# Attention by head in 64-wide tiles of the matrix array, a filled last token chunk, products of zeros ahead of the weights, and new orders

### What does this kernel compute?

```
q_s = exp(q - max_d q);  q_s = q_s / (sum_d q_s + 1e-9)          # over the head width
k_s = exp(k - max_s k);  k_s = k_s / (sum_s k_s + 1e-9)          # over the tokens
kv  = einsum('bhsd,bhse->bhde', k_s, v)                          # 64 x 64 for each batch and head
x   = einsum('bhsd,bhde->bhse', q_s, kv)                         # 2304 x 512
y   = ((x @ w1) * (x @ w2)) @ w3 @ w_out                         # 512 -> 1024 -> 1024 -> 512
out = sum over 4 experts e of p_e * (relu(y @ u1_e) @ u2_e)      # 512 -> 1024 -> 512
```

### What does the change do?

Six things change together.

1. `kv` computes one head at a time: for each pair and token chunk two matmuls with 64 columns of weights and 64 moving columns, one to the lower and one to the upper half of the PSUM partitions. `kv_scale` is one DVE operation over 128 partitions, to `kvs`, and the block of zeros is gone.
2. `attend(i, j)` takes four heads: four matmuls (eight where the block straddles two batches) of a 64x64 weight tile, from the lower or upper 64 rows to the lower or upper 64 partitions of one of two banks. It takes two ring banks at once, and `x_ready` counts both at its end. The order of the heads in `x` changes by it, and the host orders the rows of w1 and w2 to match.
3. The last token chunk is treated as 128 rows. Its transposes read 64 columns of the next pair (or zeros at the very end), and rows 64 to 127 of that chunk of `vb` are zeros, set by DVE at the start.
4. PE begins with 20 float32 products of a 128x128 tile of zeros with itself, to a ring bank that nothing uses then.
5. The lists of all engines get a new order.
6. The list of transfers does too: keys(0) goes ahead of w3 piece 2, queries(0) and values(0) behind it, and the later keys and queries move ahead of w3 pieces and of the pieces of w1 and w2.

```diff
     for c in range(CHUNKS):
-        rows = P if c < FULL else REST
-        last = nc.tensor.matmul(KV_BANK[:, gp * P:(gp + 1) * P], kx[0:rows, c, gp * P:(gp + 1) * P],
-                                vb[b % 2][0:rows, c, gp * P:(gp + 1) * P], start=c == 0, stop=c == CHUNKS - 1)
+        for s in range(2):
+            head = slice(gp * P + s * D, gp * P + (s + 1) * D)
+            last = nc.tensor.matmul(KV_BANK[s * D:(s + 1) * D, gp * D:(gp + 1) * D], kx[:, c, head],
+                                    vb[b % 2][:, c, head], start=c == 0, stop=c == CHUNKS - 1)
...
-            def attend(i, c0, c1):
+            def attend(i, j):
+
                 pe.wait_ge(kv_scaled, spans(i)[-1][0] + 1)
-                for c in range(c0, c1):
-                    pe.wait_ge(qt_copied, PAIRS * i + c + 1)
-                    pe.wait_ge(*ring_released(2 * PAIRS * i + PAIRS + c - 3))
-                    for b, o, e in spans(i):
-                        last = nc.tensor.matmul(x_bank(i, c)[:, o:e], kvbd[b % 2][:, c, :], qT[i % 2][:, c, o:e],
-                                                start=True, stop=True)
-                    last.then_inc(x_ready, 1)
+                pe.wait_ge(qt_copied, PAIRS * i + 2 * j + 2)
+                for s in range(2):
+                    pe.wait_ge(*ring_released(2 * PAIRS * i + PAIRS + 2 * j + s - 3))
+                for b, o, e in spans(i):
+                    for t in range(2):
+                        for s in range(2):
+                            last = nc.tensor.matmul(x_bank(i, 2 * j + s)[t * D:(t + 1) * D, o:e],
+                                                    kvs[b % 2][s * D:(s + 1) * D, 2 * j + t, :],
+                                                    qT[i % 2][s * D:(s + 1) * D, 2 * j + t, o:e], start=True, stop=True)
+                            if t == 1 and e == TB:
+                                last.then_inc(x_ready, 1)
...
+            pe.wait_ge(warm_zeroed, 1)
+            for _ in range(WARM):
+                nc.tensor.matmul(RING[2][:, 0:P], warm[:], warm[:], start=True, stop=True)
             pe.wait_ge(ident_ready, 1)
+            pe.wait_ge(rest_zeroed, 4)
             w_part(0, 0, 3)
             w_part(1, 0, 2)
             w_part(0, 3, 4)
             w_part(1, 2, 4)
-            w_part(2, 0, 4)
-            w_part(3, 0, 4)
+            w_part(2, 0, 2)
             key_transpose(0, 0, 2)
-            w_part(4, 0, 1)
+            w_part(2, 2, 3)
             key_transpose(0, 2, 4)
-            w_part(4, 1, 2)
+            w_part(2, 3, 4)
             key_transpose(0, 4, 5)
-            w_part(4, 2, 3)
             kv(0, 0, 4)
...
```

```diff
-            key_transpose(3, 1, 2)
-            attend(2, 3, 4)
-            key_transpose(3, 2, 3)
-            query_transpose(3, 0, 2)
-            key_transpose(3, 3, 5)
-            query_transpose(3, 2, 4)
-            attend(3, 0, 1)
-            kv(3, 0, 4)
-            attend(3, 1, 4)
+            kv(2, 2, 4)
+            key_transpose(3, 1, 2)
+            query_transpose(3, 1, 4)
+            key_transpose(3, 2, 3)
+            attend(3, 0)
+            key_transpose(3, 3, 5)
+            attend(3, 1)
+            query_transpose(4, 0, 1)
+            kv(3, 0, 2)
+            query_transpose(4, 1, 4)
+            kv(3, 2, 4)
```

More of the change, by code:

```diff
@@ L501, in _ @@
             w3t_part(2)
+            exp_k(0)
             w_rows(1)
+            key_rows(0, 0)
+            exp_q(0)
+            key_rows(0, 2)
             w3t_part(3)
-            exp_k(0)
+            key_rows(0, 4)
             w_rows(2)
+            q_transposed(0, 0, 3)
             w3t_part(4)
-            exp_q(0)
+            exp_q(1)
+            q_transposed(0, 3, 4)
+            x_part(0, 0, 2)
+            exp_k(1)
             w_rows(3)
-            key_rows(0, 0)
+            x_part(0, 2, 4)
@@ L510, in _ @@
             w3t_part(5)
[L511 to L514, removed]
+            q_transposed(1, 0, 2)
+            key_rows(1, 0)
+            exp_q(2)
+            q_transposed(1, 2, 4)
+            key_rows(1, 2)
             w_rows(4)
             w3t_part(6)
-            q_transposed(0, 0, 3)
+            key_rows(1, 4)
+            exp_k(2)
             w_rows(5)
-            q_transposed(0, 3, 4)
-            key_rows(1, 0)
-            x_part(0, 0, 2)
@@ L522, in _ @@
-            key_rows(1, 2)
             w3t_part(7)
[L524 to L528, removed]
             exp_q(3)
+            x_part(1, 0, 2)
             w_rows(6)
-            q_transposed(1, 0, 4)
-            x_part(1, 0, 3)
+            x_part(1, 2, 4)
+            q_transposed(2, 0, 1)
+            key_rows(2, 0)
             exp_k(3)
-            key_rows(2, 0)
-            x_part(1, 3, 4)
             key_rows(2, 2)
+            q_transposed(2, 1, 4)
@@ L537, in _ @@
+            exp_q(4)
+            x_part(2, 0, 2)
+            key_rows(2, 4)
             w_rows(7)
-            key_rows(2, 4)
-            q_transposed(2, 0, 3)
-            exp_q(4)
+            x_part(2, 2, 4)
+            q_transposed(3, 0, 1)
             key_rows(3, 0)
-            q_transposed(2, 3, 4)
-            x_part(2, 0, 4)
+            q_transposed(3, 1, 4)
             key_rows(3, 2)
-            q_transposed(3, 0, 2)
+            x_part(3, 0, 2)
+            exp_q(5)
+            x_part(3, 2, 4)
@@ L546, in _ @@
+            q_transposed(4, 0, 1)
             key_rows(3, 4)
[L547 to L550, removed]
+            q_transposed(4, 1, 4)
             copy_a(0, 0)
-            q_transposed(4, 0, 3)
+            x_part(4, 0, 2)
             act.wait_ge(kv_ready, B)
@@ L762, in _ @@
             w_out(3)
+            key_max(0)
             w_rows(0)
-            key_max(0)
             w3t_part(2)
+            query_max(0)
             w_rows(1)
+            key_rows(0, 1)
+            key_rows(0, 3)
+            query_sum(0)
+            query_max(1)
             w3t_part(3)
-            query_max(0)
-            w_rows(2)
-            w3t_part(4)
-            query_sum(0)
-            w_rows(3)
-            key_rows(0, 1)
-            query_max(1)
-            key_rows(0, 3)
@@ L776, in _ @@
-            w3t_part(5)
-            key_max(1)
-            query_sum(1)
             key_sum(0)
             kv_scale(0)
+            w_rows(2)
+            key_max(1)
+            w3t_part(4)
+            query_sum(1)
+            x_part(0, 0, 2)
+            query_max(2)
+            w_rows(3)
+            x_part(0, 2, 4)
+            key_rows(1, 1)
+            w3t_part(5)
+            key_max(2)
+            query_sum(2)
+            query_max(3)
+            key_rows(1, 3)
             w_rows(4)
```

211 lines of the change are left out of this document (100 added, 111 removed).

### What did one profiled run look like?

How to read it: one execution, slowest core, us unless ns; L and a number is a source line. 1 busy time by engine, 2 the same in 40 slices (tenths; PEclk the granted TensorE clock), 3 DMA queues, 4 the chain that set the end, 5 groups by cost and what they waited for, 6 DMA issues and landing times.

```text
span 1175.2 us, 15731 instructions
## 1 busy us (share of the span) xinstructions
PE 1152.9 (98%) x6040; PEld 1062.1 (90%) x6040; DVE 586.4 (50%) x877; ACT 291.1 (25%) x588; POOL 285.1 (24%) x352
## 2 busy tenths in 40 slices
PE   6999999999999989999999999999999999999998
PEld 4878999999999978999998999999998999999997
DVE  5786422212121675555555555555555555555555
ACT  4464412112121232221112222221211222222211
POOL 0465100000002222242232422422323224224210
PEclk9999999999999989999999999999999999999999
DMA  6652200000000100010100100100001001001012
GB/s 257 241 211 81 90 1 1 0 0 0 0 0 0 36 0 19 18 37 0 36 18 18 36 18 18 36 5 31 20 15 36 18 18 36 18 18 36 1 54 108
DMA packets 12588, 46.55 MB, mean 40 GB/s; under 512 B 1552, under 2 KB 1552, under 8 KB 11536
## 3 DMA queue, kind: packets, MB, share of 16 engines
q1 hardware_dynamic: 12560, 46.18, 10.9%
HBM read 41.46 MB, written 4.72 MB: 39 GB/s over the span
## 4 chain that ended last, share of the span: by engine, by line
PE 93%; DVE 4%; ACT 2%; issue 1%; DMA 0%; POOL 0%; SPq 0%; DVEq 0%
PE b_ring L1019 9%; PE b_ring L1020 9%; PE b_ring L1018 9%; PE b_w L1018 7%; PE b_w L1020 7%; PE b_w L1019 7%; PE b_kv L1020 5%; PE b_kv L1019 5%; PE b_kv L1018 5%; PE b_w3t L1018 5%; PE b_w3t L1019 5%; PE b_w3t L1020 5%; PE b_kmax L1018 4%; PE b_kmax L1020 4%; PE b_kmax L1019 4%; PE b_kv L1063 1%
## 5 line engine op out<-in xcount | busy, mean ns | idle before, releaser
L979 DVE SCALAR_TENSOR_TENSOR acc<-b_ring,pg,acc 128x512 f32<-128x512 f32 x180 | 135.1, 751 | 109.5 <-PE b_ring L1020 109.5
L1019 PE MATMUL b_ring<-u,hT 128*128 128x512 f32 x384 | 149.7, 390 | 0.0
L1020 PE MATMUL b_ring<-u,hT 128*128 128x512 f32 x384 | 149.6, 389 | 0.0
L1018 PE MATMUL b_ring<-u,hT 128*128 128x512 f32 x384 | 149.4, 389 | 0.0
L595 ACT ACTIVATE hT<-b_w 128x384 fp32r<-128x384 f32 x72 | 35.4, 492 | 449.5 <-DVE b_w L957 445.3
L380 POOL TENSOR_SCALAR uf<-stage 128x256 fp32r<-128x256 f32 x48 | 19.6, 408 | 332.7 <-PE b_w L1020 216.7
L979 DVE SCALAR_TENSOR_TENSOR acc<-b_kv,pg,acc 128x512 f32<-128x512 f32 x90 | 67.5, 751 | 59.7 <-PE b_kv L1020 59.6
L1019 PEld LDWEIGHTS b_ring<-u,hT 128*128 128x128 f32 x384 | 72.1, 188 | 15.6
L1018 PEld LDWEIGHTS b_ring<-u,hT 128*128 128x128 f32 x384 | 72.1, 188 | 15.4
L1020 PEld LDWEIGHTS b_ring<-u,hT 128*128 128x128 f32 x384 | 72.1, 188 | 15.1
L1020 PE MATMUL b_kv<-u,hT 128*128 128x512 f32 x192 | 75.5, 393 | 0.0
(11 more groups left out here) (182 smaller groups left out, 2751.5 us busy)
## 6 DMA issues: line engine op xcount, KB each, us to landing
stage<-in_exp_w SPq DMA_DIRECT2D x32, 512.0 KB, 3.3
kT<-in_k SPq DMA_DIRECT2D x4, 1152.0 KB, 7.9
qb<-in_q SPq DMA_DIRECT2D x6, 768.0 KB, 5.2
out<-acc SPq DMA_DIRECT2D x18, 256.0 KB, 2.0
stage<-in_moe_w3t SPq DMA_DIRECT2D x8, 512.0 KB, 4.7
vb<-in_v SPq DMA_DIRECT2D x4, 1024.0 KB, 6.4
stage<-in_moe_w SPq DMA_DIRECT2D x8, 512.0 KB, 3.7
wraw<-in_moe_w_out SPq DMA_DIRECT2D x4, 512.0 KB, 6.3
```

What stands on the lines that cost most here:

```text
L979: nc.vector.scalar_tensor_tensor(acc[:, tile, :], O_BANK[t % TT], scale, acc[:, tile, :], ALU.mult, ALU.add).then_inc(acc_added, 1)
L1018: nc.tensor.matmul(ps, w_hi_, x_hi_, start=start, stop=False, skip_group_check=onto)
L1019: nc.tensor.matmul(ps, w_hi_, x_lo_, start=False, stop=False, skip_group_check=onto)
L1020: return nc.tensor.matmul(ps, w_lo_, x_hi_, start=False, stop=stop, skip_group_check=onto)
```

### How long did it take before?

| | us |
|---|---|
| median of three runs | 1175.49 |
| the profiled execution's own time | 1177.04 |
| its span, first to last instruction | 1175.2 |
| PE busy | 1152.9 (98%) |
| weight loads (PEld) busy | 1062.1 (90%) |
| DVE busy | 586.4 (50%) |
| ACT busy | 291.1 (25%) |
| POOL busy | 285.1 (24%) |

### What was expected?

PE was taken to bound the kernel. Start -6.5, kv -4.5, attend +5.4 and orders +2.7 sum to -2.9 us, taking the profiled 1177.04 to 1174.1, or 1172.6 by the median; range 1160 to 1184.

### What happened to the run time?

The edit saved 1.2% of the run time.

Four runs of the changed kernel have a median of 1160.46 us (1160.11 to 1160.84); the kernel before, beside it, 1175.16. The ratio is 0.9876, 95% interval 0.9861 to 0.9891: 14.7 us faster. The forecast was 1172.6, with a range of 1160 to 1184. The time lies inside it by 0.46 us only, at the lower edge, where the rival "tiles run together" stood with 1165 "down to 1158".

What follows compares the result with a forecast made beforehand.

Steps and rivals of the forecast that it cites:

- tiles run together: Rival: an attend's four tiles run side by side, 0.85 us a call: 1165, or 1158 if kv's halves pair; chance 0.28.
- start: PE's first weight products: zeros raise the clock early and key_max(0) ahead closes the gap, -6.5 us (2.8 + 2.1 + 1.6).
- kv: fill and half width: Four kv on PE, each 4.6 us instead of 5.91, less 0.7 for cuts: -4.5 us, bounds -13.4 and +13.
- attend: Twelve attend calls on PE, 1.8 us each (1.65 over two batches), tiles partly overlapping: +5.4 us, bounds -5.4 and +18.
- orders (PE's waits): New engine lists: PE waits in five places, 4.0 us against 1.3 before: +2.7 us, 0 to +8.
- 5T: End of an attend's eight passes, T = 0.325 us each, if products start in program order: 1.62 us.
- the lower bound of 0.85: Time of one attend call if its four tiles run together, 2T + 0.2 us.
- the rule of the Trainium skill named in the prediction: For attend: packed tiles span one matmul plus some 4 ns for each tile, so a call is two passes long.
- the bound of 2.2: Time in us of one kv's 80 passes of 64 columns if the two column halves ran side by side.
- The rule that spoke against the change: Trainium skill on kv: weight loads overlap products in flight only when the row group differs; by it kv gets +13.
- The 2.8 of the slow beginning: PE's first 48 products take 13.65 us where 10.9 would do at the fast clock; 2.8 us lost.
- supply becomes the bound: Rival: ACT's long entries lie where PE wants copies, waits are 8 us instead of 4: 1177; chance 0.08.

Runs made afterwards that it cites:

- 3: Kernel before plus the 20 products of zeros, key_max(0) ahead on DVE and keys(0) ahead in the transfers: 1170.93 us, ratio 0.9957.
- experiment 4: Kernel before with the last token chunk filled to 128 rows, kv and attend still at full width: 1171.95 us, ratio 0.9966.
- 5: Changed kernel with kv back at full width, one matmul of 128 columns for each pair and chunk: 1166.11 us, ratio 0.9921.
- 6: Changed kernel with attend back at full width, block-diagonal matrix and one matmul for each pair of heads: 1164.16 us, ratio 0.9905.
- experiment 9: Changed kernel with kv and attend both back at full width, all else as changed: 1169.46 us, ratio 0.9945.
- experiment 7: Changed kernel with an attend's four products reordered so that neighbours share rows and bank: 1160.47 us, ratio 0.9872.
- experiment 1: Kernel before with only the 20 products of zeros added at PE's start: 1174.33 us, ratio 0.9988.
- experiment 11: Changed kernel with the key-denominator epsilon added by a reduction and five entries moved in the DVE and ACT lists: 1160.93 us, ratio 0.9872.

### Why was the prediction right in its range and wrong in its middle?

The terms of the sum, with what the two profiles show of each, and with what the runs gave (differences of medians):

| | forecast | by the profiles | by the runs | from experiment |
|---|---|---|---|---|
| start | -6.5 | -6.3 | -4.2 | 3 |
| kv: fill and half width | -4.5 | -13.4 | -8.9 | 4 and 5 |
| attend | +5.4 | -5.6 | -3.7 | 6 |
| orders (PE's waits) | +2.7 | +5.1 | +1.8 | 9, less 3 and 4 |
| between groups | none | +3.1 | in the others | |
| sum | -2.9 | -17.1 | -15.0 | measured in all: -14.7 |

My terms for kv and attend were PE time, and that for the orders was waits, so each compares with the column of the profiles. The runs charge to kv and attend the waits that came with them. In the column of the runs, the orders are what is left when 1169.46 is set against 1175.16 - 4.2 - 3.2 = 1167.7. It takes for granted that start and fill add up, which they need not: in experiment 4 the fill lost 1.2 us to the clock. It also prices the orders at full width; by head they weren't priced.

**attend was the step that failed**, by 11.0 us of PE time (9.1 by the medians). I wrote: "The two passes of one matmul use the same tile and can't overlap. If products start in program order", then the call ends at 5T. The first half fits: second passes start 0.34 us after first ones. The second doesn't: the four tiles start their first passes together, though each kernel instruction holds both passes, and the second passes follow together. A call is 2T and 0.15, 0.80 us, next to the lower bound of 0.85, and experiment 7 shows that the order of tiles is no condition. It is the rule of the Trainium skill named in the prediction, and the trace agrees. I had set a model of my own against it, on a row that shows no tiles at all. The rows didn't exclude either end, and then the lower one deserved more than 0.28.

**kv was mis-sized**, by 8.9 us of PE time (4.4 by the medians). The fill was right (4.44 by its own arithmetic, 4.37 measured). The error is the step "the load alone fills the 0.11 us of a full pass, and half of the columns is half of that": two 64-column passes take 0.062, not 0.11. The column halves nearly pair, as the bound of 2.2 had it. The rule that spoke against the change, that loads overlap products only where the row group differs, the trace contradicts: all 80 loads use all rows, and a kv takes 2.49 us.

**The start was too large**, by 2.3 us. What each piece does is as written: the zeros, no gap, 20.05 for w_part(2). But I took 1.6 us of lost clock from an execution in which it was lost, and turned the sum into a median by taking off another 1.6: the same time, twice. Without it the start is -4.9 against -4.2. The 2.8 of the slow beginning came from that one execution too. In it 13 of the first distances between starts are 0.39 us or more; in the profiles of `key_max(0)` ahead alone, of experiment 4 and of the changed kernel without zeros there are 8, 10 and 10. In those a slow beginning costs 1.6 to 2.2 us against one with zeros, and the zeros were worth 2.0.

**The orders were wrong in size**: PE's waits grew by 5.1 us and not by 2.7. Those for kv(0), attend(2, 0) and kv(3, 0, 2) are where I had put them (0.7, 0.6 and 1.4, for 0.7, 1.3 and 1.7), but that for kv(0) has another cause than the one I gave, since ACT stood idle before the copy. For the rest I had 0.3 in two places; there were 1.3 for `kvs`, 1.1 ahead of kv(2, 0, 2) and 0.7 for `qb`. The first comes from operations that I had costed at nothing, since PE has other work between a kv and its attend. That work lasted until 35.12, 3.8 us from the end of kv(0); held twice, DVE had `kvs` only at 36.40.

**What the sum left out** is the 3.1 us between groups: I had 0.2 or 0.3 for getting in and out of a shape in kv and attend, and nothing for the transposes beside them.

**The range held by luck**, by 0.46 us. Two large errors, in attend and kv, have the same sign, and the waits (+2.4), the changes between groups (+3.1) and the start (+2.3, by the runs) went the other way: 1172.6 - 11.0 - 8.9 + 2.4 + 3.1 + 2.3 = 1160.5. What happened is the rival "tiles run together" with kv's halves paired, and there my arithmetic was off: with -8.8 for kv, half of it given to waits, 1165 goes down to 1160.7, not to 1158; 1160.46 was measured. (By its own terms, 2.2 or 8.9 for a kv, 0.3 for the shape and 0.7 for the cuts, the bounds of kv are -12.9 and +13.9, not -13.4 and +13.) The rival "supply becomes the bound" gave 8 us of waits; there were 6.6, and they cost less than what the tiles gave.

### What carries over to other kernels?

In this kernel blocks of 64x64 or 128x64 on the array cost about what the occupied part of it says, in float32 too, so a block-diagonal product or a product of which half is thrown away is worth cutting into tiles. What it gives must then be fed, and here a third of it didn't come out (kv, fill and attend spare 19.0 us of PE time and give 12.6 by the medians), while one mended operation and mended lists gave another 5.2. When an entry moves in a list, follow who waits for it and what stands behind that one: a copy moved for 1.4 us cost 3.7 two engines further on. A tiny operation can be held for microseconds, and a hold that is covered before a change may show after it. And look at how the runs of a kernel spread before a profile's clock is taken into a sum.

### What did the runs show of the hardware?

- Four tiles over two PSUM banks and both row halves start within 0.02 us, with float32 in two passes: 0.80 us for four 64x64 tiles with 384 columns, against 1.30 for the two full-width matmuls that they replace.
- A DVE addition of 128x4 numbers took up to 2.73 us and ended each time with the POOL instruction that was running, against 0.10 with POOL idle; a reduction that reads 128x8 at the same moment took 0.15.
- 64 rows in a run of products of 128 rows cost 0.19 us at each change; filled with zeros to 128 rows, a kv of 40 passes took 4.37 us instead of 5.91.
- The granted clock in the record doesn't show everything: in the kernel without zeros the products from 8.74 us on lie 0.43 apart, and the stretch's clock stands at 1.00 (view of a stretch: length, PE, PEld, DVE, ACT, POOL, clock, DMA, GB/s). Distances between starts are the better witness.

```profile
8.74:11.50 2.76, 2.75 (x7) 2.19 (x8) 2.03 (x2) 2.34 (x3) 0.00 (x0) 1.00 1.06 423
```
- The same gap of 2.29 us let the clock fall in one profile (0.77 in the earlier trace rows) and not in two others, of experiment 1 and of experiment 4 (there the block begins at 24.11, and the clock of the stretch behind it is 1.00). Later in experiment 4 it fell after a wait of 2.10 us (0.50), and in experiment 11 after one of 3.67 (0.50); the 1.67 us between zeros and weights in experiment 9 didn't slow the products behind them (0.31 us, then 0.23 apart).
